# Order of the first two tiles in an attention and two-MLP kernel: tile 0 through both MLPs, then tile 1

**Trace summary.** The page is one execution under the profiler, slowest core; times in us unless marked ns, Lnnn a source line. Parts: engine busy times, 40 slices in busy tenths (PEclk is TensorE's granted clock), DMA queues, the critical chain, the costliest instruction groups (busy, mean ns, idle before and its releaser), DMA issues.

```text
span 2588.3 us, 34864 instructions
## 1 busy us (share of the span) xinstructions
PE 2535.2 (98%) x11352; PEld 2121.6 (82%) x11352; DVE 2144.4 (83%) x2287; ACT 1721.7 (67%) x1980; POOL 161.6 (6%) x131
## 2 busy tenths in 40 slices
PE   6799999999999999999999999999999999999999
PEld 5588888888888888888888888888888888888887
DVE  5588888888888888888888878888888888888876
ACT  2467766676667766776667666676677667766666
POOL 3200000000000000000000000000000000000000
PEclk8899999999999999999999999999999999999999
DMA  5211133223411221123222432222112211242220
GB/s 188 59 45 45 45 60 74 45 45 52 82 45 37 45 65 37 37 42 67 38 37 37 46 64 37 37 45 65 37 37 44 65 37 37 41 68 37 33 36 10
DMA packets 208582, 129.23 MB, mean 50 GB/s; under 512 B 40352, under 2 KB 184992, under 8 KB 208544
## 3 DMA queue, kind: packets, MB, share of 16 engines
q1 hardware_dynamic: 207248, 125.20, 25.3%
q10 hardware_dynamic: 1296, 3.54, 0.3%
HBM read 42.07 MB, written 12.68 MB: 21 GB/s over the span
## 4 chain that ended last, share of the span: by engine, by line
PE 87%; SPq 4%; DMA 3%; DVE 3%; ACT 2%; issue 2%; ACTq 0%; DVEq 0%
PE sums L300 14%; PE sums L302 14%; PE sums L301 14%; PE h_bank L300 12%; PE h_bank L302 12%; PE h_bank L301 12%; SPq L219 4%; PE s_bank L300 3%; PE s_bank L301 2%; PE s_bank L302 2%; DMA pt_lo<-turned 2%; DVE pt_lo L727 1%; DVE act_hi L758 1%; DVE act_lo L751 1%; DMA probs<-kv_t 1%
## 5 line engine op out<-in xcount | busy, mean ns | idle before, releaser
L751 DVE TENSOR_TENSOR act_lo<-act_full,act_hi 128x1024 fp32r<-128x1024 f32 x768 | 1010.0, 1315 | 33.7 <-ACT act_hi L553 7.5
L758 DVE CAST act_hi<-act_full 128x1024 fp32r<-128x1024 f32 x765 | 552.8, 723 | 211.8 <-ACT act_full L574 127.4
L563 ACT ACTIVATE act_full<-h_bank 128x1024 f32<-128x1024 f32 x384 | 394.4, 1027 | 404.3 <-PE h_bank L302 365.2
L300 PE MATMUL h_bank<-in_hi,w_hi 128*128 128x512 f32 x1536 | 602.8, 392 | 7.1 <-POOL w_lo L896 4.6
L300 PE MATMUL sums<-act_hi,w_hi 128*128 128x512 f32 x1536 | 599.5, 390 | 4.5 <-DVE in_lo L779 2.4
L302 PE MATMUL sums<-act_lo,w_hi 128*128 128x512 f32 x1536 | 600.8, 391 | 0.0
L302 PE MATMUL h_bank<-in_lo,w_hi 128*128 128x512 f32 x1536 | 600.3, 391 | 0.0
L301 PE MATMUL h_bank<-in_hi,w_lo 128*128 128x512 f32 x1536 | 600.0, 391 | 0.0
L301 PE MATMUL sums<-act_hi,w_lo 128*128 128x512 f32 x1536 | 599.2, 390 | 0.0
L569 ACT ACTIVATE relu<-h_bank 128x1024 f32<-128x1024 f32 x384 | 393.0, 1023 | 155.0 <-PE h_bank L302 152.7
L574 ACT ACTIVATE act_full<-relu 128x1024 f32<-128x1024 f32 x384 | 407.5, 1061 | 10.8
(11 more groups left out here) (101 smaller groups left out, 1847.2 us busy)
## 6 DMA issues: line engine op xcount, KB each, us to landing
pt_lo<-turned SPq DMA_DIRECT2D x752, 96.0 KB
inv_b<-inv_row SPq DMA_DIRECT2D x48, 256.0 KB, 4.3
y_t<-w_raw SPq DMA_DIRECT2D x48, 256.0 KB, 4.1
q_raw<-q_t SPq DMA_DIRECT2D x47, 256.0 KB, 4.1
kv_late<-kv_t SPq DMA_DIRECT2D x12, 512.0 KB, 4.9
relu<-w_all SPq DMA_DIRECT2D x8, 256.0 KB, 5.5
probs<-kv_t SPq DMA_DIRECT2D x2, 512.0 KB, 10.5
turned<-kv_t ACTq DMA_DIRECT2D x2, 512.0 KB, 14.0
```

Of the source, the lines that this page charges most:

```text
L300: nc.tensor.matmul(out, w_parts[0], m_parts[0], start=start, stop=False)
L563: nc.scalar.activation(act_full[:, p % 2, :], h_bank[p % 2][:, :], ACT.Gelu_apprx_sigmoid)\
L751: nc.vector.tensor_tensor(act_lo[p % 4][:, :], act_full[:, p % 2, :], act_hi[p % 4][:, :].bitcast(F32), ALU.subtract).then_inc(act_split, 1)
L758: nc.vector.tensor_copy(act_hi[p % 4][:, :], act_full[:, p % 2, :]).then_inc(act_hi_done, 1)
```

**Starting point.**

| what | value |
|---|---|
| time, median of 3 runs | 2605.85 us (2605.34 to 2606.14) |
| profiled execution, its own time | 2590.11 us |
| span of the profiled execution | 2588.3 us |
| TensorE (PE) busy | 2535.2 us, 98% |
| VectorE (DVE) busy | 2144.4 us, 83% |
| ScalarE (ACT) busy | 1721.7 us, 67% |
| GpSimd (POOL) busy | 161.6 us, 6% |

**Reference program.**

```python
B, N, C = q.shape                       # (2, 12288, 128)
kv_pool = kv.reshape(B, H//4, 4, W//4, 4, C).mean(axis=(2, 4))
k = v = kv_pool.reshape(B, -1, C) @ w_sr        # 768 keys for each batch
s = (q @ k.transpose(0, 2, 1)) / np.sqrt(C)
a = np.exp(s - s.max(-1, keepdims=True))
a /= a.sum(-1, keepdims=True) + 1e-09
x = (a @ v).reshape(B * N, C)
h = x @ moe_w_in                                # 128 -> 2048
x = (h * sigmoid(1.702 * h)) @ moe_w_out        # 2048 -> 128
h = np.maximum(x @ moe2_w_in, 0.0)
return (h * h) @ moe2_w_out
```

**Change tried.** The steady loop starts at tile index t = 1 and not 0. Ahead of it stand three written-out parts: first MLP of tile 0, second MLP of tile 0, first MLP of tile 1. The four scores of tile 0 are done one behind the other in four PSUM banks. The scores of tile 2 move behind the values of tile 0 and into the MLPs. Twelve of 16 weight chunks get places of their own and are loaded without a wait on the splits of earlier chunks; the third query is loaded to a place of its own (`q_third`), ahead of the row of inverse sums. Work on GpSimd is reordered, and ScalarE makes the early high parts of pairs 1, 2, 4 and 6 in place of 1, 3 and 5. The iteration t = 1 orders the ups and downs of two of its pairs in another way (`apart`).

```diff
-EARLY_HI = (1, 3, 5)
+EARLY_HI = (1, 2, 4, 6)
...
-        early_bank = (1, 2, 1, 2, 1, 2, 0, 1, 2, 1, 2, 2)
-        early_free = (0, 0, 1, 2, 3, 4, 0, 5, 6, 8, 9, 11)
-        early_scores = [score_view((h_bank[0], h_bank[1], s_bank)[n]) for n in early_bank]
-        early_turned = [h_bank[0][:, 0:KEYS], sums[:, 0:KEYS]]
+        early_bank = (1, 2, 0, 3, 1, 2, 0, 1, 2, 2, 2, 2)
+        early_exp_free = {7: 5, 8: 6, 9: 9, 10: 10, 11: 11}
+        early_lo_free = {4: 1, 5: 2, 6: 3}
+        early_scores = [score_view((h_bank[0], h_bank[1], s_bank, sums)[n]) for n in early_bank]
+        early_turned = [(h_bank[0], h_bank[1], s_bank, sums)[n][:, 0:KEYS] for n in early_bank[0:SUB]]
...
-                return in_hi[0], in_lo[0]
+                return in_hi[1], in_lo[1]
...
-        w_slot = [kv_slot[n // 2][:, n % 2 * W_CHUNK:n % 2 * W_CHUNK + W_CHUNK] for n in range(8)]
+        w_place = [kv_slot[n] for n in (4, 5, 0, 1, 2, 3, 0, 1)]
+        w_slot = [w_place[n // 2][:, n % 2 * W_CHUNK:n % 2 * W_CHUNK + W_CHUNK] for n in range(W_CHUNKS)]
+        q_third = kv_slot[9][:, 0:TOK]
...
         def first_pair(t, p):
-            return 16 * t + 8 + p if not (isinstance(t, int) and t < 0) else p
+
+            if isinstance(t, int) and t < 1:
+                return 16 * (t + 1) + p
+            return 16 * t + 8 + p
 
         def second_pair(t, p):
-            return 16 * t + 16 + p if not (isinstance(t, int) and t == TILES - 1) else 16 * t + 8 + p
+            if isinstance(t, int) and t in (0, TILES - 1):
+                return 16 * t + 8 + p
+            return 16 * t + 16 + p
 
         def positive(eng, s, value):
             if not (isinstance(value, int) and value <= 0):
                 eng.wait_ge(s, value)
 
         def iterations(eng, body):
-            body(0, 0, 0)
             body(1, 0, 0, load=True)
...
             def load_q(a):
-                if not (isinstance(a, int) and a < 1):
-                    sp.wait_ge(q_lo_done, a)
+                sp.wait_ge(q_lo_done, 2 if isinstance(a, int) and a == 3 else a)
                 sp.dma_start(q_raw[:, :], q_t[:, bass.ds(a * TOK, TOK)]).then_inc(q_in, 16)
 
             def load_w(n):
-                if n < 8:
-                    sp.wait_ge(pooled_done, n // 2 + 1)
-                else:
-                    sp.wait_ge(w_lo_done, n - 7)
-                sp.dma_start(w_slot[n % 8], w_all[:, bass.ds(W_ORDER[n] * W_CHUNK, W_CHUNK)])\
-                  .then_inc(w_in[n % 8], 16)
+                sp.dma_start(w_slot[n], w_all[:, W_ORDER[n] * W_CHUNK:W_ORDER[n] * W_CHUNK + W_CHUNK])\
+                  .then_inc(w_in[n], 16)
...
             load_q(1)
+
             sp.wait_ge(pooled_done, 3 * KV_CHUNKS // 4)
-            for n in range(8):
+            for n in range(12):
                 load_w(n)
+            sp.wait_ge(pooled_done, 10)
+            sp.dma_start(q_third, q_t[:, 2 * TOK:3 * TOK]).then_inc(q_third_in, 16)
+            load_q(3)
             spread_inv(0)
             fetch_inv(0)
-            load_q(2)
-            for n in range(8, 13):
-                load_w(n)
-            load_q(3)
-            for n in range(13, W_CHUNKS):
+            for n in range(12, W_CHUNKS):
+                sp.wait_ge(w_lo_done, n - 7)
                 load_w(n)
             move_turned(1)
+            load_q(4)
             move_turned(2)
+            move_turned(3)
...
+            def pair(m, before, p, n, src, first_sum, half=None, ready=None, apart=False):
+
+                if apart and p == LAG - 1:
+                    for e in range(2):
+                        down(before, FF // 128 - 2 + e, n - LAG)
+                    for e in range(2):
+                        up(m, 2 * p + e, n, src)
+                    return
...
+                if apart and p == LAG:
+                    for e in range(2):
+                        up(m, 2 * p + e, n, src)
+                    first_sum()
+                    for e in range(2):
+                        down(m, e, n - LAG)
+                    return
...
-            def first_half(t, before, src, half, ready=None):
+            def first_half(t, src, half):
+                first = isinstance(t, int) and t == 1
                 pe.wait_ge(x_lo_done, t + 2)
                 for p in range(PAIRS):
-                    pair(0, before, p, first_pair(t, p), src, lambda: positive(pe, y1_lo_done, t + 1),
-                         half, ready)
-
-            def second_half(t, src, free_sum, before=0, half=None, ready=None):
+                    pair(0, 0 if first else 1, p, first_pair(t, p), src,
+                         lambda: pe.wait_ge(y1_lo_done, t + 1), half, apart=first)
+            def second_half(t, src, free_sum, before=0, half=None):
                 pe.wait_ge(y1_lo_done, t + 1)
                 for p in range(PAIRS):
-                    pair(1, before, p, second_pair(t, p), src, free_sum, half, ready)
+                    pair(1, before, p, second_pair(t, p), src, free_sum, half)
...
-            early_score(0, 0)
-            early_score(0, 1)
             for j in range(SUB):
-                early_score((j + 2) // SUB, (j + 2) % SUB)
-                early_turn(j)
+                early_score(0, j)
+            early_turn(0)
+            early_turn(1)
+            early_score(1, 0)
+            early_turn(2)
+            early_score(1, 1)
+            early_turn(3)
             early_score(1, 2)
+            early_score(1, 3)
             for c in range(KC):
                 value(0, c, 0)
-            early_score(1, 3)
-            early_score(2, 0)
-            early_score(2, 1)
 
             def early_w(m):
 
@@ -454,21 +478,57 @@
                         pe.wait_ge(w_lo_done, W_RANK[(2 * m + 1) * W_QUARTER + (p - LAG) // 2] + 1)
                 return ready
 
-            def early_values(p, e):
+            def next_score(a, j):
+                score(a, j, score_view(s_bank), SUB * a + j)
+
+            next_score(2, 0)
+
+
+            def between_up(p, e):
                 if (p, e) == (0, 0):
                     pe.wait_ge(exp_done, 2 * SUB - 1)
-                if (p, e) == (0, 2):
-                    early_score(2, 2)
-                    pe.wait_ge(exp_done, 2 * SUB + 2)
-                if (p, e) == (1, 2):
-                    early_score(2, 3)
-                if p in (5, 6):
-                    value(1, 3 * (p - 5) + e, 0)
-
-            first_half(-1, None, source(1), early_values, early_w(0))
+                if (p, e) == (1, 0):
+                    pe.wait_ge(exp_done, 2 * SUB)
+                if (p, e) == (4, 2):
+                    next_score(2, 1)
+            pe.wait_ge(x_lo_done, 1)
+            for p in range(PAIRS):
+                pair(0, None, p, first_pair(-1, p), source(0), lambda: None, between_up, early_w(0))
+            pe.wait_ge(w_lo_done, W_CHUNKS // 2)
+            for p in range(PAIRS - LAG, PAIRS):
+                if p == PAIRS - 1:
+                    value(1, 0, 0)
+                    value(1, 1, 0)
+                for e in range(2):
+                    down(0, 2 * p + e, first_pair(-1, p))
+            for c in range(2, KC):
+                value(1, c, 0)
+            next_score(2, 2)
+            def between_second_up(p, e):
+                if (p, e) == (3, 0):
+                    next_score(2, 3)
+                if p >= 4 and e == 1:
+                    next_score(3, p - 4)
+            pe.wait_ge(y1_lo_done, 1)
+            for p in range(PAIRS):
+                pair(1, None, p, second_pair(0, p), source(0), lambda: pe.wait_ge(x_copied, 2),
+                     between_second_up, early_w(1))
+            def between_last_up(p, e):
+                if 3 <= p <= 5 and e > 0:
+                    value(2, 2 * (p - 3) + e - 1, 0)
+            pe.wait_ge(w_lo_done, W_CHUNKS)
+            pe.wait_ge(x_lo_done, 2)
+            for p in range(PAIRS):
+                pair(0, 1, p, first_pair(0, p), source(1), lambda: None, between_last_up)
...
+            def split_third_q_hi():
+                act.wait_ge(q_third_in, 16)
+                act.wait_ge(scores_done, SUB)
+                nc.scalar.activation(q_hi[:, :], q_third, ACT.Copy).then_inc(q_hi_done, 1)
...
+                if isinstance(n, int) and n == 0:
+                    act.wait_ge(w_lo_done, 4)
...
-            split_q_hi(2)
+            split_third_q_hi()
             early_exp(1, 1)
             early_exp(1, 2)
-            split_x_hi(0, 0, 1)
             early_exp(1, 3)
-            for j in range(SUB):
-                early_exp(2, j)
-            first_half(-1, 0, None)
+            split_x_hi(0, 0, 0)
+
+            def next_exp(a, j):
+                exp(a, j, score_view(s_bank))
+
+            for p in range(PAIRS):
+                gelu(p, first_pair(-1, p))
+                if p in EARLY_HI:
+                    act_hi_too(p, first_pair(-1, p))
+                if p == 3:
+                    next_exp(2, 0)
+                if p == 6:
```

(187 more changed lines are left out.)

**Estimate beforehand.** TensorE was taken to set the pace over most of the span; at the start, about 27 us lost (idle and low clock) in place of 40 gives 13 us gained: 2592 us, range 2582 to 2602.

**After the run.** Change in run time: -0.94%.

| what | before | after |
|---|---|---|
| time, median | 2605.99 us (4 runs, 2605.34 to 2607.23) | 2581.29 us (4 runs, 2580.54 to 2583.21) |
| ratio | | 0.9906, 95% interval 0.9889 to 0.9923 |
| profiled execution, its own time | 2590.11 us | 2581.91 us |
| its span | 2588.3 us | 2580.1 us |

The kernel is faster by 24.7 us. Two facts need separating: the timed runs differ by 24.7 us, the two spans by only 8.2 us.

A forecast was written before the change was run, and what follows sets the result against it.

The forecast's parts named there:

- lost before: TensorE from 44 to 124 us, kernel before: 40 us lost, 27 idle and 13 from a mean granted clock of 0.77.
- gap ahead of the first MLP: Between the last early value product and x of tile 0: 6 us idle kept, as the inverse sums' trip stays.
- first MLP beside GpSimd's splits: First MLP of tile 0 still runs beside GpSimd's weight splits, which stretch two act_lo to 3.74 us together: 6 us idle.
- two drains: New: one MLP of tile 0 must end before the other starts, partly filled with products of tile 1: 4 us.
- move of tile 2: New: a tighter move of tile 2's turned probabilities, 3 us; in the slower case it comes 6 us late.
- low clock: Low clock behind the gaps left in the new start costs 8 us more.
- lost after: Sum for the new kernel's start: about 27 us lost in place of 40, so 13 us gained.
- 9.8 us wait for the third query: TensorE's wait for a query's low part goes; the first MLP can start near 49 us instead of 58.
- x's own inputs: Kernel before: x_full is delayed to 53.40 us by an exponential, though its inputs are ready some 5 us earlier.
- wait for a weight chunk: Kernel before, from 44 to 124 us: 4.6 us of TensorE's idle time is a wait for a weight chunk.
- The path (trip of the inverse sums, x, first MLP): At the start, the inverse sums' trip stays on the path, since tile 0 now goes straight on.

**Why the prediction was right in direction and too small.**

**The measured outcome and its main cause.** The kernel became 24.7 us faster (ratio 0.9906, interval 0.9889 to 0.9923). In the traces the start gains 21.7 us: tile 5 is copied out at 412.69 us and not 434.37. The main cause is the order of work on TensorE, ScalarE and VectorE from the first up on, not the removed wait for the query. Three steps from the kernel before to the kernel after show this. The query's early transfer alone brought tile 5 to 433.15 us, 1.2 us earlier. The new order with tile 2's scores and exponentials still ahead of tile 0's first activation brought it to 421.42 us, 11.7 us more, though the first activation came at nearly the same time in both (68.82 and 68.15 us); TensorE was idle 8.1 us less behind it. Taking those scores and exponentials out of the way gave the last 8.7 us. In another sequence the parts come out otherwise: with the query late again in the new kernel, tile 5 came 4.4 us later.

**The step that failed: the sum of what is lost after the change.** The prediction added up 27 us of loss for the new kernel; 20.4 were measured (15.8 idle, 4.6 by the clock) against 41.8 before. A single wait of 0.2 us has no row below.

| term | predicted | measured |
|---|---|---|
| lost before (to 204 us) | 40, counted to 124 us | 29.3 idle + 12.5 clock = 41.8 |
| gap ahead of the first MLP | 6 | 9.3 |
| first MLP beside GpSimd's splits | 6 | 1.0, and that for the first activation |
| two drains | 4 | 0 |
| scores of tiles 2 and 3 within the MLPs | none | 2.4 |
| move of tile 2 | 3 | 0 |
| move of tile 3 | none | 3.0 |
| low clock | 8 | 4.6 |
| lost after | 27 | 20.4 |

The most oversized term is the one for splits beside GpSimd: it came from two act_lo that took 3.74 us together. With the splits of eight weight chunks moved beside the first MLP on purpose, act_lo did go from 1.23 to 1.82 us, and TensorE lost at most 0.6 us by tile 0's result. A slower VectorE costs only where TensorE waits for it. The two drains, where one MLP of tile 0 has to end before the other starts, were filled with products of tile 1 and left no wait at all. The clock was oversized with them: low clock goes with waits, and the waits of 9.3 and 3.0 us brought two stretches of it, 10.2 and 6.8 us long, of which only 9.1 us were busy. The gap was set too small: the row's way to DRAM took 10.22 us. The 3 us for a tighter move were right by luck: TensorE did not wait for tile 2's probabilities, and the 3.0 us went to those of tile 3, for which the kernel before waits as well (1.5 and 2.8 us in its two profiles).

**The gain was put on the wrong wait.** The prediction said that the 9.8 us wait for the third query would go and that the first MLP would start at 49 us and not 58. It started at 53.17 us and not 60.04. With the query's early transfer alone, the kernel took 0.9989 of the time before and tile 5 came 1.2 to 2.5 us earlier: a 10.9 us wait took the place of the old one, since ScalarE and VectorE, in order, hold an exponential and its maximum behind the parts of x, and x waits for the inverse sums. The prediction had x's own inputs ready some 5 us before x was scaled at 53.40 us. In the profile before, the fetch of the inverse sums is issued at 43.9 us and lands 6.0 us later, at 49.9 us, so it was 3.5 us; and in the new kernel 3.2 us more pass from x to the first up. With both, 53 us was the earliest start, not 49.

**The queue that the prediction did not name.** In the old order the first up started at 60.04 us and the first activation at 71.25 us: four exponentials of tile 2 stood ahead of it on ScalarE, each behind a score and a maximum. In the new one the two are at 53.17 and 57.47 us, 6.9 us less between them. The prediction took the 4.6 us that TensorE waited there for a wait for a weight chunk. In the old order with the query early GpSimd had split all weights before that activation, and the same wait was again 4.6 us; it is the wait for the activation. Its sum has the loss of this queue in the 40 us before and no such term after, so the time was not left out of it, but the reason was.

**What was right.** The path (trip of the inverse sums, x, first MLP), the unchanged number of matmuls (11352 in both) and the unchanged steady loop (52.02 us a tile in both), and the size of the loss before.

**What stays open.** The timed runs differ by 24.7 us and the start by 21.7. The later part differs between executions of one kernel: a second profile of the kernel before had its start within 1.3 us of the first and a span 7.9 us longer. Stretches in which transfers are slower, and tiles take up to 53.9 us, explain this in the traces; no trace shows the 2606 us of the timed runs, and what slows the transfers was not found. How the 11.7 us of the new order divide between where tile 1's values stand, when its x is asked for, and the smaller edits (early high parts, banks, the reordered pairs) was not tried. The transfers of tile 1's probabilities are not among it: with 15 of 16 left out, TensorE's waits up to 118 us stayed the same within 0.1 us.

**What to carry to other kernels.**

When a long wait is to be removed, read on each in-order engine what stands next behind it: if another late thing is due at the same place, the wait only changes its name. Look for work of a later tile that stands ahead of the first tile's first activation, since the whole pipeline behind it starts that much later. A mark inside the steady loop separates what a change did at the start from what transfers do later in the execution, which the span alone mixes.

**What the runs showed of the hardware.**

The average time of a 512-byte packet in one execution goes from about 40 to 70 or 80 ns and back in some 950 to 1000 us. In seven of the eight traces this falls at nearly the same times of the execution, whichever the kernel. In the eighth, of the old order with most transfers of tile 1's probabilities left out, it came some 150 to 200 us earlier. A loop whose transfers end just in time loses 0.5 to 2 us a tile in those stretches.

The length of a short wait of TensorE does not by itself tell whether half clock follows. At the wait for tile 3's probabilities, 3.0 us was followed by 6.8 us at half clock (kernel after). A wait of 2.2 us (new order with tile 2's scores put back ahead), one of 2.4 us (old order with the query early) and one of 2.4 us (new order with the query late) were each followed by about 3.4 us of it. A wait of 2.3 us (new order with half the weights late) and one of 2.8 us (second profile of the kernel before) were followed by none.
